# The opening of an attention and two-layer mixture kernel: a third unit buffer, a split first load, column-tiled router products, a new order

**Profile.** The page is one execution under the profiler, slowest core; times in us unless marked ns, Lnnn a source line. Parts: engine busy times, 40 slices in busy tenths (PEclk is TensorE's granted clock), DMA queues, the critical chain, the costliest instruction groups (busy, mean ns, idle before and its releaser), DMA issues. The chain is left out here.

```text
span 925.5 us, 14803 instructions
## 1 busy us (share of the span) xinstructions
PE 888.1 (96%) x5812; PEld 858.8 (93%) x5812; DVE 524.3 (57%) x1055; ACT 320.9 (35%) x539; POOL 284.4 (31%) x281
## 2 busy tenths in 40 slices
PE   6899999999999999999999999995999999999997
PEld 4699998998999999999999999995999999999997
DVE  6697166246426606606614623929757767767763
ACT  3253122222212213213222221224455656646642
POOL 2445133315304504413332421333133332323301
PEclk9899999999999999999999999998899999999999
DMA  8633004004003102200300200075266756757630
GB/s 310 240 121 110 1 8 140 10 1 143 14 2 111 44 1 66 89 1 28 119 9 1 69 1 21 7 280 207 100 245 256 291 217 271 310 195 305 261 133 21
DMA packets 23611, 110.03 MB, mean 119 GB/s; under 512 B 3482, under 2 KB 11694, under 8 KB 18676
## 3 DMA queue, kind: packets, MB, share of 16 engines
q1 hardware_dynamic: 19428, 98.03, 29.0%
q0 software_dynamic: 3968, 10.84, 3.1%
q10 hardware_dynamic: 144, 0.20, 0.1%
HBM read 99.59 MB, written 10.83 MB: 119 GB/s over the span
## 5 line engine op out<-in xcount | busy, mean ns | idle before, releaser
L465 PE MATMUL bank<-xnt_hi,wgv_hi 128*128 128x384 f32 x576 | 198.3, 344 | 0.9 <-ACT y L552 0.6
L465 PE MATMUL bank<-xnt_hi,wgv_lo 128*128 128x384 f32 x576 | 192.9, 335 | 0.0
L465 PE MATMUL bank<-xnt_lo,wgv_hi 128*128 128x384 f32 x576 | 192.6, 334 | 0.0
L819 POOL TENSOR_TENSOR hid_lo<-h,hid_hi 128x384 fp32r<-128x384 f32 x96 | 99.4, 1036 | 302.5 <-ACT hid_hi L558 294.1
L732 DVE TENSOR_TENSOR sig<-bank,sig 128x384 f32<-128x384 f32 x96 | 52.9, 551 | 183.3 <-ACT sig L562 182.0
L465 PEld LDWEIGHTS bank<-xnt_hi,wgv_hi 128*128 128x128 f32 x576 | 108.3, 188 | 1.8 <-ACT y L552 1.0
L465 PEld LDWEIGHTS bank<-xnt_lo,wgv_hi 128*128 128x128 f32 x576 | 108.4, 188 | 0.0
L465 PEld LDWEIGHTS bank<-xnt_hi,wgv_lo 128*128 128x128 f32 x576 | 108.1, 188 | 0.0
L1560 POOL DMA_INDIRECT out<-ey,row_token x31 | 41.9, 1351 | 196.2 <-DVE ey L1480 184.4
L495 PE MATMUL bank<-wo_hi,hid_lo 128*128 128x400 f32 x288 | 99.5, 345 | 0.0
L495 PE MATMUL bank<-wo_lo,hid_hi 128*128 128x400 f32 x288 | 99.4, 345 | 0.0
(11 more groups left out here) (197 smaller groups left out, 1678.2 us busy)
## 6 DMA issues: line engine op xcount, KB each, us to landing
w_raw<-w SPq DMA_DIRECT2D x38, 1536.0 KB, 10.0
unit<-qka SPq DMA_DIRECT2D x24, 768.0 KB, 5.9
x_rows<-y SPq DMA_DIRECT2D x24, 192.5 KB, 3.4
vals<-v SPq DMA_DIRECT2D x24, 192.0 KB, 2.5
y<-wo_turned SPq DMA_DIRECT2D x4, 576.0 KB, 4.4
landing<-wg SPq DMA_DIRECT2D x3, 768.0 KB, 5.4
landing<-wv SPq DMA_DIRECT2D x3, 768.0 KB, 7.4
landing<-wo SPq DMA_DIRECT2D x3, 576.0 KB, 3.8
```

Of the source, the lines that this page charges most:

```text
L465: mm = pe.matmul(gv_bank(k)[w][:, 0:STEP_N], wp[:, w, k, kc, :], xp[:, h, kc, :], start=(kc == 0 and n == 0), stop=(kc == KC - 1 and n == 2))
L819: pool.tensor_tensor(hid_lo[:, k, :], h32[:, k % 2, :], hid_hi[:, k, :].bitcast(F32), ALU.subtract)\
```

**Timings so far.**

| | before |
|---|---|
| median of three runs | 929.41 us |
| profiled execution: its own time, and its span | 927.59 us, 925.5 us |
| busy: PE, PEld | 888.1 us (96%), 858.8 us (93%) |
| busy: DVE, ACT, POOL | 524.3, 320.9, 284.4 us |
| DMA, mean over the span | 119 GB/s |
| granted TensorE clock, mean over the span | 0.987 |
| granted TensorE clock, 25 to 30 us and 30 to 35 us | 0.82, 0.50 |
| first load that TensorE waits for | until 6.86 us |

**Computes.**

```python
# q, k, v, alpha: batch 4, heads 8, sequence 768, head_dim 48
for t in range(S):
    state = alpha[:, :, t, :, None] * state + np.einsum('bhd,bhe->bhde', k[:, :, t], v[:, :, t])
    y[:, :, t] = np.einsum('bhd,bhde->bhe', q[:, :, t], state)
x = y.transpose(0, 2, 1, 3).reshape(3072, 384)
# gated layer, d_ff 1536
rms = np.sqrt(np.mean(x * x, axis=-1, keepdims=True) + 1e-06)
xn = x / rms * rms_g
g = xn @ w_gate
x = (g / (1 + np.exp(-g)) * (xn @ w_val)) @ w_out
# mixture of 8 experts, one per token, 1024 hidden
logits = x @ moe2_w_gate
e_idx = np.argmax(logits, axis=1)
out = gate * sigmoid(x @ moe2_w_output_gate)[chosen] * (np.maximum(x @ w1[e], 0) @ w2[e])
```

**Change tried.** The first unit's alpha is a load of its own, ahead of its q and k. The constants come in two loads. The third unit gets buffers of its own for q, k, alpha and for values, and is loaded without a wait. Three of the four turned parts of `w_out` have buffers of their own. The router's three products write three column tiles of 32 partitions, each with its own start and stop, and what was a transpose becomes a product with a matrix `fold` that also sums the three. One piece less is split in the opening and one more in step 0. The list of every engine in the opening is written anew.

```diff
-        turned_in = sem("turned_in")
+        turned_in = [sem(f"turned_in{n}") for n in range(4)]
...
+             ("below_third", ...), ("third_unit", [P, PAIRS, 3, P], F32), ("third_vals", [P, DM], F32),
+             ("turned_too", [P, 2, STEP_T, DM], F32),
...
-        EARLY_PIECES = 3
+        EARLY_PIECES = 2
...
         def pe_router(pe, n):
-            pe.wait_ge(turned_in, 16 * (n + 1))
+            pe.wait_ge(turned_in[n], 16)
             if n >= 2:
                 pe.wait_ge(router_kept, n - 1)
             for k in range(KC):
-                mm = pe.matmul(router_b[n % 2][0:2 * EXPERTS, 0:OUT_PIECE * P], wr_sb[:, k, :],
-                               y1[:, :, P * k:P * k + P], start=(k == 0), stop=(k == KC - 1))
+                mm = pe.matmul(router_b[n % 2][TILE * k:TILE * (k + 1), 0:OUT_PIECE * P], wr_sb[:, k, :],
+                               turned_at(n)[:, :, P * k:P * k + P], start=True, stop=True)
...
         def pe_turn_router(pe):
             pe.wait_ge(router_kept, OUT_PIECES)
             pe.wait_ge(state_ready, STEP_T)
+            pe.wait_ge(rest_in, 16)
...
-                mm = pe.transpose(router_rows_b[...], router_turned(n)[:, P * j:P * j + P], ident[...])
+                mm = pe.matmul(router_rows_b[...], router_turned(n)[:, P * j:P * j + P],
+                               const("fold")[0:KC * TILE, :], start=True, stop=True)
...
 # sync
-                load_unit(sp, 0, 0)
-                sp.dma_start(con[:, :], consts).then_inc(consts_in, 16)
-                load_unit(sp, 0, 1)
+                sp.dma_start(unit[:, 0, :, 2, :], qka[0][:, :, 2, :]).then_inc(alpha_in, 16)
+                sp.dma_start(unit[:, 0, :, 0:2, :], qka[0][:, :, 0:2, :]).then_inc(qka_in[0], 16)
+                sp.dma_start(con[:, 0:FIRST_CONSTS], consts[:, 0:FIRST_CONSTS]).then_inc(consts_in, 16)
+                load_values(sp, 0, 0)
+                load_qka(sp, 0, 1)
+                sp.dma_start(con[:, FIRST_CONSTS:], consts[:, FIRST_CONSTS:]).then_inc(rest_in, 16)
+                load_values(sp, 0, 1)
+                load_unit(sp, 0, 2)
                 sp.dma_start(wr_sb[:, :, :], wr).then_inc(wr_in, 16)
-                load_turned(0)
                 load_piece(0, 0)
                 load_piece(1, 0)
+                for n in range(3):
+                    load_turned(n)
                 sp.wait_ge(zeroed, 1)
                 # two stores of the zero row, to zero_row_stored
-                sp.wait_ge(scores_ready, 1)
-                load_qka(sp, 0, 2)
-                load_turned(1)
-                load_values(sp, 0, 2)
                 load_piece(2, 0)
-                load_turned(2)
+                load_qka(sp, 0, 3)
+                load_turned(3)
                 load_piece(3, 1)
-                load_unit(sp, 0, 3)
-                load_turned(3)
+                load_values(sp, 0, 3)
                 load_piece(4, 2)
                 load_piece(5, 3)
 # scalar: rms load only after qka_in[0]; then
-                act_router(act, 0)
-                act_piece(act, 0)
-                for c in range(STEP_T):
-                    act_squares(act, 0, c)
-                    if c + 1 < STEP_T:
-                        act_kt(act, 0, c + 1, early_tr_b)
-                        act_piece(act, c + 1)
-                    act_router(act, c + 1)
-                    act_xhi(act, 0, c, 0, early_xt_b)
+                act_squares(act, 0, 0)
+                act_kt(act, 0, 1, early_tr_b)
+                act_xhi(act, 0, 0, 0, early_xt_b)
+                act_piece(act, 0)
+                act_squares(act, 0, 1)
+                act_router(act, 0)
+                act_router(act, 1)
+                act_piece(act, 1)
+                act_kt(act, 0, 2, early_tr_b)
+                act_xhi(act, 0, 1, 0, early_xt_b)
+                act_router(act, 2)
+                act_squares(act, 0, 2)
+                act_router(act, 3)
+                act_xhi(act, 0, 2, 0, early_xt_b)
 # tensor, after scores and turned k of unit 0
-                pe_router(pe, 0)
-                for c in range(STEP_T):
-                    pe_values(pe, 0, c, early=True)
-                    if c + 1 < STEP_T:
-                        pe_scores(pe, 0, c + 1)
-                        pe_turn_k(pe, 0, c + 1, early_tr_b)
-                    pe_router(pe, c + 1)
-                    pe_turn_x(pe, 0, c, early_xt_b)
+                pe_values(pe, 0, 0, early=True)
+                pe_scores(pe, 0, 1)
+                pe_turn_k(pe, 0, 1, early_tr_b)
+                pe_turn_x(pe, 0, 0, early_xt_b)
+                pe_values(pe, 0, 1, early=True)
+                pe_router(pe, 0)
+                pe_router(pe, 1)
+                pe_scores(pe, 0, 2)
+                pe_turn_k(pe, 0, 2, early_tr_b)
+                pe_turn_x(pe, 0, 1, early_xt_b)
+                pe_router(pe, 2)
+                pe_values(pe, 0, 2, early=True)
+                pe_router(pe, 3)
                 pe_turn_router(pe)
+                pe_turn_x(pe, 0, 2, early_xt_b)
 # vector: qhat of units 0, 1 and 2 here; before only that of unit 0. The end of its list
+                dve_piece(dve, 1)
+                dve_xlo(dve, 0, 1, 0, early_xt_b)
+                dve_rest(dve, 0, 3)
+                dve_state(dve, 0, 2)
+                dve_xn(dve, 0, 2)
+                decays(0, 3)
+                dve_xlo(dve, 0, 2, 0, early_xt_b)
 # gpsimd
-                pool_hats(pool, 0, 1)
-                for c in range(STEP_T):
-                    pool_rinv(pool, 0, c)
-                    if c + 1 < STEP_T:
-                        pool_sprime(pool, 0, c + 1)
-                        pool_hats(pool, 0, c + 2)
+                pool_hats(pool, 0, 1, q_too=False)
+                pool.wait_ge(rest_in, 16)
+                pool_rinv(pool, 0, 0)
+                pool_sprime(pool, 0, 1)
+                pool_rinv(pool, 0, 1)
+                pool.wait_ge(third_in, 16)
+                pool_hats(pool, 0, 2, q_too=False)
+                pool_sprime(pool, 0, 2)
+                pool_rinv(pool, 0, 2)
+                pool_hats(pool, 0, 3)
```

More of the change, by code:

```diff
@@ L47 @@
 WIDTHS = dict(ident=P, causal=P, before=P, ones=P, iota=P, expert=EXPERTS, expert_next=EXPERTS,
-              owed=UNITS, column=COLS + 1, restart=EXPERTS * EARLY, place=SLOTS, minus_half=1, eps=1)
+              owed=UNITS, column=COLS + 1, restart=EXPERTS * EARLY, place=SLOTS, minus_half=1, eps=1, fold=2 * EXPERTS)
 OFFSET, _at = {}, 0
@@ L53 @@
 CONSTS = _at
+FIRST_CONSTS = OFFSET["causal"] + WIDTHS["causal"]
+TILE = 32
 ROW_RING, RAW, EY_RING = 4, 3, 4
@@ L79, in constants @@
     put("eps", 1e-6)
+    put("fold", (row < KC * TILE) & (row % TILE == np.arange(2 * EXPERTS)))
     return c
@@ L112, in build @@
         consts_in = sem("consts_in")
+        rest_in = sem("rest_in")
+        alpha_in = sem("alpha_in")
+        third_in = sem("third_in")
+        third_v_in = sem("third_v_in")
         qka_in = [sem(f"qka_in{n}") for n in range(2)]
@@ L255, in build @@
              ("sprime", [P, PAIRS, 2 * HD], F32), ("xn", [P, DM], F32), ("rms_sb", [P, DM], F32),
-             ("wr_sb", [P, KC, 2 * EXPERTS], F32)],
+             ("wr_sb", [P, KC, TILE], F32)],
             [("rows", [P, ROW_RING, 2, ROW], F32), ("is_row", [P, UNITS, P], F32R),
@@ L269, in build @@
         zero_row = sprime[0:1, :, :].rearrange("p a e -> p (a e)")
-        projection, (_, landing), expert = shared(
+        projection, (_, third_unit, third_vals, turned_too, _, landing), expert = shared(
             [("wo_hi", [P, FC, WIDE], F32R), ("wo_lo", [P, FC, WIDE], F32R), ("hid_hi", [P, FC, STEP_N], F32R),
              ("hid_lo", [P, FC, STEP_N], F32R)],
-            [("below_landing", [P, FC * (2 * WIDE + STEP_N)], F32), ("landing", [P, 3, FC // 3 * DM], F32)],
+            [("below_third", [P, FC * 2 * WIDE], F32), ("third_unit", [P, PAIRS, 3, P], F32), ("third_vals", [P, DM], F32),
+             ("turned_too", [P, 2, STEP_T, DM], F32),
+             ("below_landing", [P, FC * STEP_N - PAIRS * 3 * P - DM - 2 * STEP_T * DM], F32),
+             ("landing", [P, 3, FC // 3 * DM], F32)],
             [("w2_hi", [P, 2, EC, DM], F32R), ("eh_hi", [P, 2, EC, SLOT], F32R), ("eh_lo", [P, 2, EC, SLOT], F32R),
@@ L323, in st, with is_third, unit_at, vals_at @@
             return (CHUNKS - 1) * b + min(c + 1, CHUNKS - 1)
+        def is_third(b, c):
+            return isinstance(b, int) and (b, c) == (0, 2)
         def landed(b, c):
-            return 16 * (CHUNKS // 2 * b + c // 2 + 1)
+            loads = CHUNKS // 2 * b + c // 2 + 1
+            if c % 2 == 0 and not (isinstance(b, int) and b == 0 and c < 2):
+                loads = loads - 1
+            return 16 * loads
+        def unit_at(b, c):
+            return third_unit[:, :, :, :] if is_third(b, c) else unit[:, c % 2, :, :, :]
+        def vals_at(b, c):
+            return third_vals[:, :] if is_third(b, c) else vals[:, c % 2, :]
         def body_units(b):
@@ L376, in pe_values @@
```

(132 more changed lines are left out.)

**Outcome.** Run time went up by 0.99%.

The changed kernel took 937.71 us (median of seven runs, 932.80 to 943.76) against 928.18 us for the kernel before (median of seven, 927.43 to 931.10). The ratio is 1.0099 with a 95% interval of 1.0074 to 1.0125: slower by about 1%, and with a wider spread.

What follows compares the result with a forecast made beforehand. After the first projection TensorE is nearly always busy, so an earlier start should carry to the end. The opening ending about 4.3 us sooner, less 1.8 us for step 0, gave 2.5 us less: 926.9 us, range 922.5 to 931.0.

Steps and rivals of the forecast that it cites:

- if the clock holds, about 2.3 us return: Opening, third unit: filling TensorE's 3.20 us gap with router products would return about 2.3 us lost to half clock.
- I charge 1.8 us: Step 0: one more weight piece and the fifth unit's load queued behind a waiting piece would cost 1.8 us.
- strongest counter-case: Later unit loads stall VectorE twice in step 0, TensorE follows by 5 to 6 us, opening gains only 3; about 932 us.
- The third unit's scores 1.2 us sooner: Opening: the third unit's scores, at 29.70 us before, would begin about 1.2 us sooner, limited by the late first sprime.
- The first sprime: Opening: it waits for zero-row stores behind five large loads, so it would run at about 22 us instead of 20.37.
- Column tiles: Router products before the first projection: three tiles at once save about 1.4 of 2.11 us each, 2.8 us for two.
- The fourth unit's decays: End of the opening: moved ahead of the last xlo, they would cost 1.61 us and a little more, about 2.0.

**Why the prediction was wrong.**

The forecast was 926.9 us, 2.5 less than before; it came out about 9.5 us more. **The main cause is two losses of like size.** TensorE ran the new opening and the start of step 0 at half clock. And two unit loads, queued behind late weight pieces, held up step 0. Ten useless products that kept TensorE busy brought the first projection (the first product of step 0) from 45.18 to 40.73 us in the profiled executions; moving the two unit loads alone brought step 0 from 61.25 to 56.65 us. With both, and the zero-row stores moved too, the rewritten kernel took 926.5 us, 0.9967 (0.9954 to 0.9980) of the time before.

- **The step that failed first: "if the clock holds, about 2.3 us return".** I took the half clock of the old opening to come from one pause of 3.20 us, and counted it as removed. The new order spread pauses over the opening (0.78, 1.26 and 2.01 us), and in the profiled execution the granted clock was at half from about 16 to 33 us, where the old one had it only from about 28 to 35. The second unit's products of values with sprime took 5.3 us (24.04 to 29.37) where they had taken 2.8. At 43.1 us the clock fell once more, and the first fifteen products of step 0 ran 0.32 us apart instead of 0.174, which is 2.2 us. Why it fell there is open. It fell ahead of the last pause of 1.17 us, behind one of 0.6 us and the new narrow fold products. With useless products in place of the pause of 0.6 us it still fell, at 40.2 us, with TensorE shown busy since 28.4; with the loads moved as well, the clock stayed at full through the same order. No run left the fold products out.
- **"I charge 1.8 us" for step 0: the mechanism, late unit loads, was right, its size was not.** Step 0 took 7.0 us more. The named stalls came where they were named, VectorE's scans waiting 1.89 and 3.56 us for the fifth and sixth unit. Moving those loads ahead gave back 4.6 us, part of it a stretch at half clock from 84 to 87.5 us that followed the second stall; the half-clock start explains 2.2; 0.2 us is left for the extra piece. I had seen both loads, put their full price into the strongest counter-case only, and used a third of it in the sum.
- **The third unit's scores 1.2 us sooner: they came 2.5 us later**, at 32.17 us. With useless products holding the clock and every load where the change had put it, they came at 28.40, 1.3 sooner than before. So the chain of engines was estimated well, and the clock was not. The gap ahead of them was not closed either: at full clock TensorE still paused there for 1.4 us, and for 2.3 us with the loads moved too.
- **The first sprime (the scaled state that the second unit's products of values need) at about 22 us, for the zero-row stores queued behind large loads: right** (22.92). Its price depends on the clock. With TensorE kept busy, moving the stores and the unit loads too shifted the first projection only from 40.73 to 40.42 us, partly because the useless products then stood in the way. Without useless products both moves brought it 2.6 us sooner than in the changed kernel (42.56), at half clock. And the wait can itself cost the clock: with the unit loads moved alone, the clock held until TensorE had to wait 4.01 us for this sprime, and fell in that wait.
- **Column tiles: right.** Three router products took 0.85 us at full clock instead of 2.11, a saving of 1.26 where 1.4 was forecast; the first two of the four such groups ran at half clock, at 1.50 us. The Trainium skill, "TensorEngine Tiling (Array Packing)", section "Key Properties", says that different tiles can load weights and multiply in parallel; the trace agrees, by 0.85 against 2.11 us.
- **Left out: the fold products, and with them a right number by luck.** These twelve products with the matrix `fold` took 2.85 us ahead of the last turned x (40.44 to about 43.3), where the transposes they replace took 0.9 us behind it. The last normalised x was ready at 41.23 us and was turned only at 43.14, 1.9 us later. The fourth unit's decays, which I had priced at 2.0 us, ran beside these products, and VectorE then idled 1.40 us before the last xlo (the low part of the turned x, which the first projection waits for): in that trace they cost nothing, and the price stood for a wait that I had not seen. With the fold products put behind, and TensorE kept busy, no gain could be told (927.35 against 926.50 us): the last xlo was done at 40.50 us, and TensorE was busy with the fold products until the first projection at 41.16.
- **The strongest counter-case**, two stalls of VectorE by late unit loads and 932 us in all, came nearest; it still credited the opening with 3 us, which lost 1.3.

The 1.9 us behind step 0 are not the change's own. From the last h of step 0 to the end the eight profiled executions took 826.5 to 832.7 us with the same program; the kernel before took 827.4, the changed kernel 829.3, and the changed kernel with only the zero-row stores moved 826.5. A pause of 1.0 us in the last step, before a product that reads is_row, is in every trace; it was followed by a stretch at half clock in the changed kernel's profiled execution (610 to 617 us) and not in that of the kernel before. That this stretch makes up the 1.9 us is argued, not tested.

**What to carry to other kernels.**

A reorder that removes one long TensorE pause and leaves several short ones can lose the clock for longer than before; count the pauses of the new order, not only its chain, and where they cannot be avoided try products of no use in them, but not ahead of work that is ready. When loads share one queue in program order, moving work from one stage to the next also moves every load behind it: for each load, ask what the entry in front of it now waits for. And when a counter-case names a wait that the listing already shows, its price belongs into the sum.

**What the runs showed of the hardware.**

**Short pauses cost the clock, and not in every execution.** In the changed kernel's profile the granted clock fell at about 16 us in a pause of 1.26 us, after one of 0.78 us with products in between; the execution with the zero-row stores moved had the same products and much the same pauses up to there and kept full clock until about 35 us. A single pause of 1.0 us in the last step was followed by half clock in five of the eight profiled executions and not in the other three. Pauses are not all of it: with useless products in the opening the clock fell at 40.2 us, with TensorE shown busy since 28.4. The Trainium skill, "TensorE: Matmul & The Clock Gate", section "Part 1: The HAM clock gate", says that throttled is the default state and that activity releases it, and that how many products run cold at a kernel's start differs between runs of the same kernel. The traces agree in that the clock rose again while products ran (at 33 and at 50 us in the changed kernel), and show the like variation at 16 us and in the last step. The scatter of the times goes with the clock, run by run: the seven runs of the changed kernel span 11 us, from 932.80 us at a mean granted clock of 0.979 to 943.76 at 0.972; the six with the loads moved and TensorE kept busy span 2.2 us, from 925.96 us at 0.988 to 928.15 at 0.986.

**Useless work paid for itself.** Ten products of 128x128 by 128x256 added to TensorE, 5.4 us by the sum of their durations, made the kernel faster: 932.94 us with them (1.0028 of the kernel before, run beside it), 937.71 us without (1.0099). It is not free where TensorE has nothing to wait for: with the zero-row stores moved, four of them stood ahead of work that was ready, and that work began about 2 us later (21.60 against 19.57 us).
